# The score stage opens with chunks of 1, 1, 2 tiles and ends with 4, 4, 3, and TensorE sums the second powers of the first two tiles

## The diff under test

The list of chunks changes at both ends: 1, 1, 2, 2, 2, 2, 2 for 1, 2, 2, 2, 2 at the opening, and 4, 4, 3 for 4, 4, 2 at the end. The second powers of the first two tiles are no longer added by VectorE; TensorE sums them over the partitions into `Y`, in four products with two columns of ones, and the later sums are added to that in PSUM. There are 8 products before the first chunk instead of 10, and the 3 products of filling behind it are gone. ScalarE's queue issues three loads of q instead of two. TensorE begins a chunk when its high parts and k's remainder are there, and waits for q's remainder after the first tile's 512-column products. At the end VectorE cuts the last chunk before it adds the second powers of the two last chunks; TensorE does the first held chunk's `score_rest` of the first half right behind its 512-column products, the rest of that half ahead of `q_sq_ready`, and the second half in pieces of 5, 4 and 2 tiles. The diff without two lines that declare semaphores:

```diff
--- before.py
+++ after.py
@@ -44,8 +44,8 @@
     TPP = N // P
     CH = 4
     assert SHORT and SHORT % SQ == 0 and N % P == 0 and C == 2 * P and FT1 == 16 and FT2 == 12
-    FIRST = [1, 2, 2, 2, 2]
-    FINAL = [CH, CH, 2]
+    FIRST = [1, 1, 2, 2, 2, 2, 2]
+    FINAL = [CH, CH, 3]
     LOOPED = (TPP - sum(FIRST) - sum(FINAL)) // CH
     chunk_tokens = FIRST + [CH] * LOOPED + FINAL
     CHUNKS = len(chunk_tokens)
@@ -65,11 +65,11 @@
     assert all(placed(c) + n <= RAW_TILES for c, n in enumerate(chunk_tokens))
     PARTS = 4
     SQUARES = 2
-    WARM = 10
-    FILLERS = (3,)
-    BY_ACT = 2
-    WIN_AT = len(FIRST) + 1
+    WARM = 8
+    BY_ACT = 3
+    WIN_AT = len(FIRST)
     HELD = len(FINAL)
+    ADDED_FROM = 2
     K0, QH, K1, QL = range(4)
 
     VDMA = 16 * GROUPS
@@ -457,8 +457,10 @@
                 if c:
                     nc.scalar.activation(parts[part][:, 0:n, QH, :], tiles_of(q_raw, c),
                                          ACT.Copy).then_inc(q_hi_ready, 1)
-                if c >= SQUARES:
-                    act.wait_ge(sums_updated, c - SQUARES + 1)
+                if SQUARES <= c < SQUARES + ADDED_FROM:
+                    act.wait_ge(ramp_summed, c - SQUARES + 1)
+                elif c >= SQUARES:
+                    act.wait_ge(sums_updated, c - SQUARES - ADDED_FROM + 1)
                 nc.scalar.activation(q_sq[c % SQUARES][:, 0:n, :], tiles_of(q_raw, c),
                                      ACT.Square).then_inc(squared, 1)
 
@@ -484,11 +486,12 @@
             nc.scalar.activation(tau_ident[:, :], ident[:, :], ACT.Copy, scale=inv_tau[:, 0:1])\
                 .then_inc(tau_ident_ready, 1)
 
+            act.wait_ge(q_sq_ready, 1)
+            for m in range(CT):
+                last = nc.scalar.activation(q_norms[:, m:m + 1], Y[m][:, 0:1], ACT.Sqrt)
+            last.then_inc(q_norms_ready, 1)
             act.wait_ge(k_sq_ready, 1)
             nc.scalar.activation(score[:, 0, :], S_HIGH[0], ACT.Copy).then_inc(high_copied, 1)
-            act.wait_ge(q_sq_ready, 1)
-            nc.scalar.activation(q_norms[:, :], Q_SQ[:, 0:2 * CT].rearrange(
-                "p (m x) -> p x m", x=2)[:, 0], ACT.Sqrt).then_inc(q_norms_ready, 1)
             act.wait_ge(k_sq_ready, 2)
             nc.scalar.activation(k_norms[:, :], k_sq[:, :], ACT.Sqrt).then_inc(k_norms_ready, 1)
             load_table(ACT.Exp, 1)
@@ -649,7 +652,8 @@
 
             nc.vector.memset(sums, 0.0).then_inc(sums_zero, 1)
             total = q_sq[(CHUNKS - 2) % SQUARES]
-            assert chunk_tokens[CHUNKS - 2] == CH and chunk_tokens[CHUNKS - 1] == 2
+            last_tiles = chunk_tokens[CHUNKS - 1]
+            assert chunk_tokens[CHUNKS - 2] == CH
 
             def chunk(c, n):
                 part = c % PARTS
@@ -658,42 +662,43 @@
                     step(nc.vector.tensor_copy(parts[part][:, 0:n, QH, :], tiles_of(q_raw, c)))
                     after()
                 dve.wait_ge(k_hi_ready, c + 1)
-                cut_k = nc.vector.tensor_tensor(
+                nc.vector.tensor_tensor(
                     k_part(part, n, 1), split_channels(tiles_of(k_raw, c)),
-                    k_part(part, n, 0).bitcast(F32), ALU.subtract)
-                if c == 0:
-                    cut_k.then_inc(pair_cut, 1)
-                else:
+                    k_part(part, n, 0).bitcast(F32), ALU.subtract).then_inc(pair_cut, 1)
+                if c:
                     dve.wait_ge(q_hi_ready, c)
                 nc.vector.tensor_tensor(parts[part][:, 0:n, QL, :], tiles_of(q_raw, c),
                                         parts[part][:, 0:n, QH, :].bitcast(F32), ALU.subtract)\
                     .then_inc(chunk_cut, 1)
-                if c == 0:
+
+            def add_squares(c, n):
+                if c == ADDED_FROM:
                     dve.wait_ge(sums_zero, 1)
                 else:
-                    dve.wait_ge(sums_updated, c)
-                if c < CHUNKS - 1:
-                    dve.wait_ge(squared, c + 1)
-                square = q_sq[c % SQUARES]
-                if c < CHUNKS - 1:
-                    out = total if c == CHUNKS - 2 else sums
-                    nc.vector.tensor_tensor(out[:, 0:n, :], sums[:, 0:n, :], square[:, 0:n, :],
-                                            ALU.add).then_inc(sums_updated, 1)
-                else:
-                    nc.vector.tensor_tensor(total[:, 0:2, :], total[:, 0:2, :], total[:, 2:4, :],
-                                            ALU.add).then_inc(sums_halved, 1)
-                    dve.wait_ge(tau_loaded, 16)
-                    nc.vector.reciprocal(inv_tau[:, :], tau_t[:, :]).then_inc(inv_tau_ready, 1)
-                    dve.wait_ge(sums_halved, 1)
-                    dve.wait_ge(squared, c + 1)
-                    step(nc.vector.tensor_tensor(total[:, 0:2, :], total[:, 0:2, :],
-                                                 square[:, 0:2, :], ALU.add))
-                    after()
-                    nc.vector.tensor_tensor(total[:, 0, :], total[:, 0, :], total[:, 1, :],
-                                            ALU.add).then_inc(totals_ready, 1)
-
-            for c, n in enumerate(chunk_tokens):
-                chunk(c, n)
+                    dve.wait_ge(sums_updated, c - ADDED_FROM)
+                dve.wait_ge(squared, c + 1)
+                out = total if c == CHUNKS - 2 else sums
+                nc.vector.tensor_tensor(out[:, 0:n, :], sums[:, 0:n, :],
+                                        q_sq[c % SQUARES][:, 0:n, :], ALU.add)\
+                    .then_inc(sums_updated, 1)
+
+            for c in range(CHUNKS):
+                chunk(c, chunk_tokens[c])
+                if ADDED_FROM <= c < CHUNKS - 2:
+                    add_squares(c, chunk_tokens[c])
+            add_squares(CHUNKS - 2, CH)
+            dve.wait_ge(sums_updated, CHUNKS - 1 - ADDED_FROM)
+            dve.wait_ge(squared, CHUNKS)
+            step(nc.vector.tensor_tensor(total[:, 0:last_tiles, :], total[:, 0:last_tiles, :],
+                                         q_sq[(CHUNKS - 1) % SQUARES][:, 0:last_tiles, :], ALU.add))
+            dve.wait_ge(tau_loaded, 16)
+            nc.vector.reciprocal(inv_tau[:, :], tau_t[:, :]).then_inc(inv_tau_ready, 1)
+            after()
+            step(nc.vector.tensor_tensor(total[:, 0:2, :], total[:, 0:2, :], total[:, 2:4, :],
+                                         ALU.add))
+            after()
+            nc.vector.tensor_tensor(total[:, 0, :], total[:, 0, :], total[:, 1, :],
+                                    ALU.add).then_inc(totals_ready, 1)
             dve.wait_ge(consts_ready, 6)
             dve.wait_ge(gram_done, 1)
             for m in range(CT):
@@ -899,31 +904,34 @@
                                         parts[b][:, t, QH, :], start=False, stop=final,
                                         skip_group_check=True)
 
-            for c, n in enumerate(chunk_tokens[0:CHUNKS - HELD]):
-                if c == 0:
-                    pe.wait_ge(pair_cut, 1)
-                else:
-                    pe.wait_ge(chunk_cut, c + 1)
-                for t in range(n):
-                    with_gram(c, t, 0, False)
-                    if c == 0:
-                        with_gram(c, t, 1, False)
-                        pe.wait_ge(chunk_cut, 1)
-                    last = score_rest(c, t, 0, False)
-                    if c:
-                        with_gram(c, t, 1, False)
-                    last = score_rest(c, t, 1, False)
-                last.then_inc(chunk_used, 1)
-                if c < len(FILLERS):
-                    keep_busy(FILLERS[c], ones)
-
-            held = list(range(CHUNKS - HELD, CHUNKS))
-            for c in held:
-                pe.wait_ge(chunk_cut, c + 1)
+
+            def add_squares(c):
+                pe.wait_ge(squared, c + 1)
                 for t in range(chunk_tokens[c]):
                     for m in range(CT):
-                        last = with_gram(c, t, m, c == CHUNKS - 1 and t == chunk_tokens[c] - 1)
-            last.then_inc(gram_done, 1)
+                        last = nc.tensor.matmul(Y[m][:, 0:2],
+                                                q_sq[c % SQUARES][:, t, P * m:P * (m + 1)],
+                                                ones[:, 0:2], start=c == 0 and t == 0, stop=False,
+                                                skip_group_check=True)
+                last.then_inc(ramp_summed, 1)
+
+            for c, n in enumerate(chunk_tokens[0:CHUNKS - HELD]):
+                pe.wait_ge(pair_cut, c + 1)
+                if c:
+                    pe.wait_ge(q_hi_ready, c)
+                for t in range(n):
+                    for m in range(CT):
+                        with_gram(c, t, m, False)
+                    if t == 0:
+                        pe.wait_ge(chunk_cut, c + 1)
+                    for m in range(CT):
+                        last = score_rest(c, t, m, False)
+                last.then_inc(chunk_used, 1)
```

(30 more changed lines are left out.)

## The program it belongs to

```python
qn = q / (np.linalg.norm(q, axis=1, keepdims=True) + 1e-06)   # norm over the tokens
kn = k / (np.linalg.norm(k, axis=1, keepdims=True) + 1e-06)
s = kn.transpose(0, 2, 1) @ qn / tau                          # 256 x 256
a = np.exp(s - s.max(-1, keepdims=True))
a /= a.sum(-1, keepdims=True) + 1e-09
x = (v @ a).reshape(6016, 256)
h = x @ w_in;  x = (h * np.clip(h + 3.0, 0.0, 6.0) / 6.0) @ w_out        # 256 -> 2048 -> 256
g = x @ w_gate;  x = (g / (1.0 + np.exp(-g)) * (x @ w_val)) @ w_out2     # 256 -> 1536 -> 256
```

## Where the time went without the edit

| | |
|---|---|
| time, median of 3 runs | 1157.94 us (1157.88 to 1157.96) |
| the profiled execution: its time / its span | 1158.03 us / 1156.2 us |
| PE busy | 1151.5 us, 100% of the span |
| DVE busy / ACT busy / POOL busy | 571.3 us (49%) / 497.2 us (43%) / 46.2 us (4%) |
| share of the chain that ended last | PE 98%, DVE 1% |
| 20 to 40 us of the span: PE, DVE, ACT busy in each 5 us | 5.00, 5.00, 5.00 us |
| the same stretch, mean busy share of the DMA engines | 1.03 to 1.10 |

### One profiled run, no edit

The page is one execution under the profiler, slowest core; times in us unless marked ns, Lnnn a source line. Parts: engine busy times, 40 slices in busy tenths (PEclk is TensorE's granted clock), DMA queues, the critical chain, the costliest instruction groups (busy, mean ns, idle before and its releaser), DMA issues.

```text
span 1156.2 us, 14488 instructions
## 1 busy us (share of the span) xinstructions
PE 1151.5 (100%) x5298; PEld 968.9 (84%) x5298; DVE 571.3 (49%) x851; ACT 497.2 (43%) x824; POOL 46.2 (4%) x44
## 2 busy tenths in 40 slices
PE   9999999999999999999999999999999999999998
PEld 8888888888888888888888888888888888888998
DVE  8966345445435535535534544543553553553443
ACT  8876334334424424424433433442442442443342
POOL 0264100000000000000000000000000000000000
PEclk9999999999999999999999999999999999999999
DMA  9930000000001001001000000000100100000000
GB/s 365 328 98 3 1 19 19 1 18 18 0 0 36 0 0 36 0 0 36 0 0 18 18 0 18 18 0 0 36 0 0 32 0 0 19 1 1 19 1 14
DMA packets 58393, 33.90 MB, mean 29 GB/s; under 512 B 49024, under 2 KB 53248, under 8 KB 58368
## 3 DMA queue, kind: packets, MB, share of 16 engines
q1 hardware_dynamic: 57856, 32.97, 9.2%
q10 hardware_dynamic: 512, 0.59, 0.1%
HBM read 27.39 MB, written 6.16 MB: 29 GB/s over the span
## 4 chain that ended last, share of the span: by engine, by line
PE 98%; DVE 1%; DMA 0%; issue 0%; ACT 0%; SPq 0%; DVEq 0%
PE ps L1000 55%; PE pair L1034 22%; PE y L1034 16%; PE ps L890 2%; PE ps L896 1%; PE ps L898 1%; PE y L1090 1%; PE y L981 0%; PE pair L981 0%; DMA k_raw<-in_k 0%; PE pair L1090 0%; DVE parts L661 0%; DVE pair L680 0%; DVE parts L668 0%; PE ps L1113 0%; PE pair L1071 0%
## 5 line engine op out<-in xcount | busy, mean ns | idle before, releaser
L587 ACT ACTIVATE act_hi<-act_full 128x512 fp32r<-128x512 f32 (+1 forms) x336 | 209.4, 623 | 348.3 <-DVE act_full L812 204.2
L789 DVE TENSOR_TENSOR act_lo<-act_full,act_hi 128x512 fp32r<-128x512 f32 (+1 forms) x336 | 232.6, 692 | 232.4 <-ACT act_hi L587 232.4
L812 DVE TENSOR_TENSOR act_full<-factor,ps 128x512 f32<-128x512 f32 (+1 forms) x144 | 97.4, 676 | 227.6 <-PE ps L1000 226.2
L800 DVE SCALAR_TENSOR_TENSOR act_full<-factor,ps 128x512 f32<-128x512 f32 (+1 forms) x192 | 129.4, 674 | 103.0 <-ACT factor L568 101.9
L568 ACT ACTIVATE factor<-ps 128x512 f32<-128x512 f32 (+1 forms) x192 | 113.1, 589 | 140.6 <-PE ps L1000 140.5
L1000 PE MATMUL ps<-vt_hi,eff_hi 128*128 128x512 f32 (+1 forms) x384 | 147.7, 385 | 0.0
L1000 PE MATMUL ps<-vt_hi,eff_lo 128*128 128x512 f32 (+1 forms) x384 | 147.7, 385 | 0.0
L578 ACT ACTIVATE factor<-ps 128x512 f32<-128x512 f32 (+1 forms) x144 | 84.6, 588 | 142.9 <-PE ps L1000 141.5
L1000 PE MATMUL ps<-vt_lo,eff_hi 128*128 128x512 f32 (+1 forms) x384 | 145.7, 384 | 0.0
L1034 PE MATMUL pair<-act_hi,mid_hi 128*128 128x512 f32 (+1 forms) x378 | 145.6, 385 | 0.0
L1034 PE MATMUL pair<-act_hi,mid_lo 128*128 128x512 f32 (+1 forms) x378 | 145.6, 385 | 0.0
(11 more groups left out here) (152 smaller groups left out, 1342.5 us busy)
## 6 DMA issues: line engine op xcount, KB each, us to landing
out<-y_nat SPq DMA_DIRECT2D x45, 128.0 KB, 2.1
v_nat<-in_v SPq DMA_DIRECT2D x44, 128.0 KB, 2.4
k_raw<-in_k SPq DMA_DIRECT2D x9, 512.0 KB, 8.2
q_raw<-in_q SPq DMA_DIRECT2D x9, 512.0 KB, 9.0
win_raw<-in_moe_w_in SPq DMA_DIRECT2D x8, 256.0 KB, 9.2
mid_raw<-in_moe_w_out SPq DMA_DIRECT2D x4, 512.0 KB, 6.4
gate_raw<-in_moe_w_gate SPq DMA_DIRECT2D x2, 768.0 KB, 7.2
val_raw<-in_moe_w_val SPq DMA_DIRECT2D x2, 768.0 KB, 5.1
```

Source lines behind the costliest of these rows:

```text
L587: nc.scalar.activation(act_hi[:, slot, 0:w], act_full[t % 2][:, 0:w], ACT.Copy)\
L789: nc.vector.tensor_tensor(act_lo[:, slot, 0:w], act_full[t % 2][:, 0:w], act_hi[:, slot, 0:w].bitcast(F32), ALU.subtract)\
L800: nc.vector.scalar_tensor_tensor(act_full[t % 2][:, 0:w], factor[:, 0:w], 1.0, H[bank_of(b)][:, 0:w], ALU.min, ALU.mult)\
L812: nc.vector.tensor_tensor(act_full[t % 2][:, 0:w], factor[:, 0:w], H[bank_of(b + 1)][:, 0:w], ALU.mult)\
```

## Measured

Change in run time: +0.24%.

| | before | after |
|---|---|---|
| time, median of 15 runs each | 1157.96 us | 1160.67 us (1160.07 to 1161.45) |
| ratio to before, 95% interval | | 1.0024 [1.0017, 1.0031] |
| profiled execution: time / span | 1158.03 / 1156.2 us | 1161.45 / 1159.7 us |
| mean granted clock of TensorE | 1.0 | 0.999 |

The change made the kernel slower, by 2.7 us in the medians. The profiled execution of after is the longest of its 15, so its trace shows 3.4 us.

The account below looks back on a forecast made before the run. TensorE, without idle time from 15.63 us on, was taken as the bound; its start 0.9 to 1.2 us earlier and the second fold's wait on a sum 0.1 to 0.6 us later nearly cancel: 1157.9 us, range 1156.8 to 1158.8.

Parts of the forecast that it names:

- a gain at the opening cancelled at the end: Whole kernel: TensorE 0.9 to 1.2 us earlier to the held chunks, nearly cancelled by the wait at the second fold.
- Two products of warm-up fewer end it about 0.9 us sooner: Opening, TensorE: 20 warm-up passes take 4.34 us, 0.22 each; dropping two products ends them about 0.9 us sooner.
- The forecast's 4.34 us: Opening, TensorE: time given for the 20 passes of warm-up to the next start, 0.22 us each.
- TensorE comes 0.9 to 1.2 us earlier to the held chunks: Score stage: one tile more done before the first chunk of two, VectorE still the pace; TensorE 0.9 to 1.2 us earlier.
- VectorE's totals, ready at 46.91, hardly move: Score stage's end: two tiles fewer to add offset waiting for ScalarE's last cuts and both adds behind the last cut.
- The sum comes near 47.7, where it was at 47.13: Score stage's end: TensorE sums the totals after all held first-half products, near 47.7 us instead of 47.13.
- The 7.8 us of products ahead of it: Score stage's end, TensorE before the sum: 22 products of 512 columns and 22 of 256, from near 39.9 us.
- A later sum delays the second fold as much, however early TensorE is: Second fold: needs GpSimd's fourth piece, 54.87 against 55.0 us, almost no slack; a sum 0.1 to 0.6 us later delays it equally.
- The products with ones delay the ramp: Opening: four products with ones, about 0.25 us each, 1 us in all, delay the ramp; part of the 1159.0 us case.
- the worst case that the prediction worked out: Whole kernel: later sum costs the whole 0.6 us and products with ones 1 us, giving 1159.0 us; slower given 0.03.

## Looking back

### Why the prediction was wrong

The forecast was 1157.9 us, a gain at the opening cancelled at the end; the kernel took 1160.67 us against 1157.96. **The largest cause is one line that the prediction did not price: the third load of q on ScalarE's DMA queue.** With two loads there and all else of the change the kernel took 1159.32 us; with the end order of before it took 1160.58 us with three such loads and 1159.34 with two. Each set against the kernel before as measured beside it, that is 1.23 and 1.24 of the 2.7 us. **Most of the rest belongs to the lists of chunks and the order at the end together**: with two loads, lists and end order of before the kernel took 1158.34 us, which is not told apart from before; with two loads and only one of lists and order put back it took 1159.30 and 1159.34 us. Against the kernel before as measured beside them these are 0.54, 1.46 and 1.42 us more, so some 0.9 us belongs to the two, and the last 0.5 us lies inside the interval (ratio 0.9993 to 1.0012). No run puts back the list's opening and its end one by one; that the end is what costs is read from the traces.

**"Two products of warm-up fewer end it about 0.9 us sooner": right.** The warm-up took 16 passes instead of 20; with the loads on time TensorE's first product of the score began at 4.43 us, 0.9 us earlier than the 5.29 before. (The forecast's 4.34 us is the busy time of the warm-up's weight loads; from their start to the next product it is 4.29 us, which changes nothing.)

**"TensorE comes 0.9 to 1.2 us earlier to the held chunks": wrong as shipped, nearly right without the third load.** This is the step that failed first. It took the loads to land as before. They did not: the first load of k of two tiles landed 6.4 us after its issue instead of 4.1, ScalarE waited 2.85 us, and TensorE came to the held chunks 2.2 us later than before. From 4 to 5 us SyncE's queue, with the awaited load in it, moved 0.13 MB beside the third load, and 0.27 MB without it. With two loads on ScalarE's queue it began them at 40.10 us, 0.8 us earlier than before (40.93 for the same tile).

**"VectorE's totals, ready at 46.91, hardly move": wrong, by 1.5 us even with the loads on time.** They came at 48.40 us there, and at 49.80 as shipped. Two terms were mis-sized. The last cut gained nothing from the adds that VectorE was spared: it ended at 45.08 us against 45.13, since VectorE then waited 0.87 us for ScalarE, which makes as many cuts and second powers as before. And both adds, 1.22 and 0.96 us, moved behind that cut: from its end to the totals it is 3.3 us, against 1.8 before.

**"The sum comes near 47.7, where it was at 47.13": right in direction, too small.** It came at 48.54 us with the loads on time and at 50.76 as shipped. The 7.8 us of products ahead of it were right: as shipped it came 7.67 us after TensorE's start on the held chunks, without a wait, and so later than the totals. What the prediction saw in TensorE's own order is there with the loads on time too: with VectorE's add put back ahead of the last cut, and the totals ready at 46.76, the sum still began only at 47.92 us behind the products.

**"A later sum delays the second fold as much, however early TensorE is": the effect was right, the way was not.** With the loads on time a sum 1.41 us later ended in a first down projection 1.27 us later (69.44 against 68.17), although TensorE had come 0.8 us earlier to the held chunks. But TensorE did not wait for GpSimd's pieces; it waited 0.74 us for the exponential, ahead of the first transposes, because the whole chain from the sum on had moved. From there to the end nothing moved: 1088.0 to 1088.1 us in each of the kernels.

**"The products with ones delay the ramp": not seen.** Taking them out of the kernel with two loads and the end and lists of before gave 1158.28 against 1158.34 us.

**The loss that was left out of the range.** The range ended at 1158.8 us, below even the worst case that the prediction worked out, 1159.0, and that case was made of the terms that it had. A wait for memory at the opening was none of them, although loads of other sizes on other queues are part of the change, and ScalarE's wait for the first load of k of two tiles was already 1.16 us before:

```profile
5.30 0.67 ACT L454 ACTIVATE parts<-k_raw 128x512 fp32r<-128x512 f32 x1 [1.16 <-DMA k_raw<-in_k]
```

What stays open: why the DMA engines moved so little from 4 to 5 us. It goes with the lists that open with two one-tile chunks, 215 GB/s with three loads of q on ScalarE's queue and 266 with two, against 381 before and 381 with three loads and the lists of before; no run here shows its cause. That the third load makes the awaited load late was shown by taking it away. The Trainium skill, page "DMA: Bandwidth & Descriptors", section "Queues, rings and completion order", states that each DMA engine takes turns between the queues that have work for it, a packet at a time. The trace agrees in that both queues were served: from 4 to 5 us ScalarE's queue had 29.5% of the engines and SyncE's, with the awaited load in it, 49.1%, against 85.3% when ScalarE's had no load left.

### What to carry to other kernels

Where four engines and the DMA run in step, find the one whose work the change does not shorten before counting what the others are spared: here it was ScalarE's cuts, and VectorE's saved adds became a wait for them. Price where loads are issued as well as what they carry: a load moved to a second queue ran beside the load that was needed first and took 29.5% of the engines. And what is put behind the last arrival, an add or one more held tile, was paid nearly in full on the chain to the next stage (a sum 1.41 us later, a first down projection 1.27 us later), so count the work from that arrival to the end of the chain, and not the work of the stage.

### What the runs showed of the hardware

The granted clock of TensorE fell after the idle stretch that the late load made. Windows of 1 us of the changed kernel (span, its length, busy time and instructions of PE, PEld, DVE, ACT and POOL, granted clock, DMA share, GB/s):

```profile
8.00:9.00 1.00, 0.00 (x0) 0.00 (x0) 0.18 (x1) 0.88 (x2) 0.00 (x0) 1.00 1.06 404
...
11.00:12.00 1.00, 1.00 (x6) 0.90 (x5) 1.00 (x3) 1.00 (x3) 0.00 (x0) 0.54 1.05 418
12.00:13.00 1.00, 1.00 (x4) 0.82 (x4) 1.00 (x2) 1.00 (x4) 0.00 (x0) 0.50 1.05 426
13.00:14.00 1.00, 1.00 (x6) 0.99 (x5) 1.00 (x3) 1.00 (x3) 0.00 (x0) 0.50 1.02 414
```

It stood at 1.0 (2.4 GHz) while TensorE waited 2.02 us to 9.56, and at 0.50 (1.2 GHz) from about 11 to 14 us, when TensorE was at work again. The changed kernel with the end order of before did the same: a wait of 2.01 us to 9.76, and 0.50 from 11 to 14 us. In the kernel before, which waited 0.26 us ahead of its second chunk, it stayed at 1.0. The half pace is a part of why TensorE lost more than its wait in the profiled execution: it came to the held chunks 43.09 - 40.10 = 3.0 us later than with the load on time. But it is not the main part of the kernel's loss: in ten of its 15 runs the mean granted clock was 1.0, and these took 1160.07 to 1160.98 us; the five with 0.999, the profiled one among them, took 1160.77 to 1161.45.

The same two subtractions of `win_lo` took VectorE 2.38 us with the lists and the end order of before and two loads, and 3.42 us with the changed lists, at the same place, while GpSimd made other pieces; a subtraction of this size took 0.69 us in the score stage, where GpSimd was idle. The Trainium skill, page "SBUF — State Buffer", section "Who interferes with whom", states that a VectorE instruction with two inputs from SBUF contends with a GpSimd instruction that reads SBUF; the rows agree. Which of the two loses shows in the rows of the tile (count, shortest/median/longest ns, first and last start). In the kernel before, where VectorE's first subtraction began as a GpSimd piece began, it took 681 ns and that piece 1808; the second took 1777:

```profile
L418 POOL TENSOR_TENSOR win_lo<-win_raw,win_hi x2: 1320/1564/1808, 52.9 to 54.2; 128x512 fp32r<-128x512 f32 x2
L715 DVE TENSOR_TENSOR win_lo<-win_raw,win_hi x2: 681/1229/1777, 54.2 to 54.8; 128x512 fp32r<-128x512 f32 x2
```

With the changed lists, the end order of before and two loads it began 0.1 us behind a GpSimd piece; it took 1719 ns, and that piece 1.30 us:

```profile
L418 POOL TENSOR_TENSOR win_lo<-win_raw,win_hi x2: 1298/1300/1301, 53.4 to 54.7; 128x512 fp32r<-128x512 f32 x2
L719 DVE TENSOR_TENSOR win_lo<-win_raw,win_hi x1: 1719/1719/1719, 54.8 to 54.8; 128x512 fp32r<-128x512 f32 x1
```

With three loads in place of two, otherwise the same, it took 1690 ns. So the same subtraction cost 1 us more or less by where it fell against GpSimd's pieces, and in both kernels in which it cost more TensorE waited at the fifth fold, 0.57 and 0.53 us.
